# Loads on a second queue, weighted sums a step later, and the first dense groups begun early in an attention + feed-forward kernel

### Which function is being tuned?

```python
# 1. attention, 8 heads of 64: a band of |i-j| < 16, plus 24 block summaries (max of k, mean of v over 32)
k_sum = k.reshape(B, H, nb, 32, D).max(axis=3)
v_sum = v.reshape(B, H, nb, 32, D).mean(axis=3)
scores_l = where(|i-j| < 16, scale * q @ k.T, -1e9)
scores_s = scale * q @ k_sum.T + log(32)
a = softmax(concat([scores_l, scores_s]))
x = a @ concat([v, v_sum])                      # -> (2, 768, 512)
# 2. token mixing of rank 32 and a feed-forward block 512 -> 2048 -> 512
u = x + (x.T @ U @ V).T
x = u + relu(u @ w_ch1) @ w_ch2
# 3. gated block with a one-token shift
xk = mu_k * x + (1 - mu_k) * x_prev;  xr = mu_r * x + (1 - mu_r) * x_prev
out = sigmoid(xr @ w_r) * (relu(xk @ w_k)**2 @ w_v)
```

### What was edited?

Six loads of the start move from SyncE's queue to ScalarE's. The weighted sums of units 0 and 1 are both done at step 2. The means of head pairs 1, 2 and 3 are made in the scores of units 4, 6 and 9 in place of 3, 5 and 8. `spread_means(1)` and `load_q(3)` now stand ahead of the first two weight parts and of `mu`, and `load_v(4)` ahead of `spread_means(3)`. `add_mix` stands ahead of the scores of its step. At the end of batch 0's attention the product with U is cut in two, the turns of x are threaded between other products, the late products use other banks, and the first two dense groups do their first three chunks ahead of the quarter's loop.

```diff
--- before.py
+++ after.py
@@ -31,10 +31,10 @@
 PREV = [max([-1] + [j for j in range(g) if BANK[j] == BANK[g]]) for g in range(16)]
 PREV = [p if p >= 0 else max(j for j in range(16) if BANK[j] == BANK[g]) - 16 for g, p in enumerate(PREV)]
 PB, VB = 5, 6
-MEANS_AT = {1: 0, 3: 1, 5: 2, 8: 3, 11: 4, 13: 5, 16: 6, 19: 7}
+MEANS_AT = {1: 0, 4: 1, 6: 2, 9: 3, 11: 4, 13: 5, 16: 6, 19: 7}
 MEANS_COL = 2 * COLS
 UX_AT, UX_COL = {7: 0, 10: 1}, 2 * COLS + 2 * D
-UX_LATE = {2: 1, 3: 0}
+UX_LATE = {2: 0, 3: 5}
 
 PARTS_B0 = [(2, "w2", 0), (4, "w2", 1), (9, "w1", 0), (11, "w1", 1)]
 PARTS_B1 = [(1, "w2", 0), (3, "w2", 1), (5, "m2", 0), (7, "m2", 1), (9, "w1", 0), (11, "w1", 1)]
@@ -47,6 +47,11 @@
 def s_bank(v, h):
 
     return (3 if v >= NU or v % 2 == 0 else 0) + h
+
+
+def summed_at(v):
+
+    return [] if v < 2 else [0, 1] if v == 2 else [v - 1]
 
 
 def x_bank(n, c):
@@ -203,26 +208,20 @@
             load_k(0)
             load_v(0)
             load_k(1)
-            load_q(1)
             load_v(1)
-            sp.dma_start(U4[:, :, :], Um).then_inc(small_in, 16)
-            sp.dma_start(V4[:, :], V4_in).then_inc(small_in, 16)
-            load_k(2)
-            load_q(2)
-            load_v(2)
             spread_means(0)
             load_k(3)
+            spread_means(1)
+            load_q(3)
             load_part(1, w1_part(0, 0))
             load_part(2, w1_part(0, 1))
             sp.dma_start(mu[:, :, 0, :], mu_in).then_inc(small_in, 16)
-            spread_means(1)
-            load_q(3)
             load_k(4)
             load_v(3)
             spread_means(2)
             load_q(4)
+            load_v(4)
             spread_means(3)
-            load_v(4)
             load_k(5)
             load_part(3, w2_part(0, 0))
             load_part(4, w2_part(0, 1))
@@ -358,6 +357,12 @@
         def _(act):
             act.dma_start(qt[0][:, 0:4 * HALF], qT[0, :, 0:4 * HALF]).then_inc(q0_in, 16)
             act.dma_start(qt[0][:, 4 * HALF:S], qT[0, :, 4 * HALF:S]).then_inc(q_in[0], 16)
+            act.dma_start(qt[1][:, :], qT[1]).then_inc(q_in[1], 16)
+            act.dma_start(kT[2][:, :], kT_in[2]).then_inc(k_in[2], 16)
+            act.dma_start(qt[2][:, :], qT[2]).then_inc(q_in[2], 16)
+            act.dma_start(vwin[2][0:BAND, :, :], vw_in[2]).then_inc(v_in[2], 16)
+            act.dma_start(U4[:, :, :], Um).then_inc(small_in, 16)
+            act.dma_start(V4[:, :], V4_in).then_inc(small_in, 16)
 
             def exps(v):
                 for k in range(4):
@@ -550,12 +555,12 @@
                 nc.vector.tensor_tensor(u_lo[:, d, CH * c:CH * c + CH], src, w.bitcast(f32), ALU.subtract).then_inc(ulo_done, 1)
 
             block_max(0)
+            masked_max(0)
             block_max(1)
-            masked_max(0)
             masked_max(1)
             for v in range(NU):
-                if v > 0:
-                    normalise(v - 1)
+                for w in summed_at(v):
+                    normalise(w)
                 if v + 2 < NU:
                     masked_max(v + 2)
                 if v in (2, 4, 7, 9):
@@ -569,11 +574,11 @@
                         u_low(n - 2, c, bank(x_bank(n - 2, c), CH), 2 * (n - 2) + c + 1)
             split_mix(2, UX_LATE[2])
             normalise(NU - 1)
-            for n in (2, 3):
-                if n == 3:
-                    split_mix(3, UX_LATE[3])
-                for c in range(2):
-                    u_low(n, c, bank(x_bank(n, c), CH), 2 * n + c + 1)
+            for c in range(2):
+                u_low(2, c, bank(x_bank(2, c), CH), 5 + c)
+            split_mix(3, UX_LATE[3])
+            for c in range(2):
+                u_low(3, c, bank(x_bank(3, c), CH), 7 + c)
 
             def quarter(b, Q, parts):
                 D0 = 16 * Q
@@ -673,14 +678,6 @@
                     last = mm(o, al, bh, False, i == n - 1)
                 return last
 
-            def first_group(o, rows):
-                for i, (ah, al, bh, bl) in enumerate(rows):
-                    pe.wait_ge(ulo_done, 2 * i + 1)
-                    mm(o, ah, bh, i == 0, False)
-                    mm(o, ah, bl, False, False)
-                    last = mm(o, al, bh, False, i == DC - 1)
-                return last
-
             def scores(v):
                 p, u = divmod(v, UNITS)
                 q, k = qt[p % NBUF], kwin[p % 2]
@@ -761,10 +758,12 @@
                 for t in (2 * u, 2 * u + 1):
                     turn(bank(x_bank(n, t // 3), 128, 128 * (t % 3)), xnat[:, t, 128 * n:128 * n + 128], t % 3 == 0)
 
-            def u_times_x(n, at):
-                pe.wait_ge(xn_done, UNITS * n + UNITS)
+            def u_times_x(n, at, lo=0, hi=T):
+                pe.wait_ge(xn_done, UNITS * n + hi // 2)
                 pe.wait_ge(small_in, 48)
-                for t in range(T):
+                if n == PAIRS - 1:
+                    pe.wait_ge(pt_done, NU)
+                for t in range(lo, hi):
                     last = mm(bank(at, 128, UX_COL), U4[:, t, :], xnat[:, t, 128 * n:128 * n + 128], t == 0, t == T - 1)
                 return last
 
@@ -779,9 +778,11 @@
             scores(1)
             for v in range(NU):
                 n, k = divmod(v, UNITS)
-                if v > 0:
-                    times_v(v - 1)
+                for w in summed_at(v):
+                    times_v(w)
                 transpose_p(v)
+                if k == 0 and n > 1:
+                    add_mix(n - 2)
                 if k == 1 and n > 0:
                     turn_x(v - 4)
                     turn_x(v - 3)
@@ -789,16 +790,31 @@
                     turn_x(v - 3)
                 if v + 2 < NU:
                     scores(v + 2)
-                if k == 0 and n > 1:
-                    add_mix(n - 2)
             pe.wait_ge(m_done, 4 * NU)
             u_times_x(2, UX_LATE[2]).then_inc(ux_done, 1)
+            turn_x(NU - 3)
             times_v(NU - 1)
             add_mix(2)
-            for v in range(NU - 3, NU):
-                turn_x(v)
-            u_times_x(3, UX_LATE[3]).then_inc(ux_done, 1)
+            turn_x(NU - 2)
+            u_times_x(3, UX_LATE[3], 0, 4)
+            turn_x(NU - 1)
+            u_times_x(3, UX_LATE[3], 4, T).then_inc(ux_done, 1)
+
+            def first_layer(f, chunks):
+                for i in chunks:
+                    pe.wait_ge(ulo_done, 2 * i + 1)
+                    a, o = slice(128 * f, 128 * f + 128), bank(BANK[f], CH)
+                    mm(o, w_hi[:, i, a], u_hi[:, i, 0:CH], i == 0, False)
+                    mm(o, w_hi[:, i, a], u_lo[:, i, 0:CH], False, False)
+                    last = mm(o, w_lo[:, i, a], u_hi[:, i, 0:CH], False, i == DC - 1)
+                return last
+
+            pe.wait_ge(mix_ok, 3)
+            pe.wait_ge(wlo_done, 2)
+            first_layer(0, (0, 1))
             add_mix(3)
+            first_layer(0, (2,))
+            first_layer(1, (0, 1, 2))
 
             def u_times_x_b1():
                 pe.wait_ge(xn_done, 2 * NU)
@@ -833,7 +849,6 @@
                     if g < 8:
                         c, f = divmod(g, 4)
                         if Q == 0 and g == 0:
-                            pe.wait_ge(m_done, 4 * NU)
                             pe.wait_ge(vm_done, 5)
                         if Q == 0 and g == 2:
                             pe.wait_ge(yt_done, 6)
@@ -842,8 +857,10 @@
                         if g == 0:
                             pe.wait_ge(wlo_done, parts_before(b, Q))
                         a, w = slice(128 * f, 128 * f + 128), slice(CH * c, CH * c + CH)
-                        rows = [(w_hi[:, i, a], w_lo[:, i, a], u_hi[:, i, w], u_lo[:, i, w]) for i in range(DC)]
-                        last = first_group(o, rows) if Q == 0 and g == 0 else split3(o, rows)
+                        if Q == 0 and g < 2:
+                            last = first_layer(g, (3,))
+                        else:
+                            last = split3(o, [(w_hi[:, i, a], w_lo[:, i, a], u_hi[:, i, w], u_lo[:, i, w]) for i in range(DC)])
                     else:
                         c, d = divmod(g - 8, DC)
                         if g == 8:
```

### Where does the old version spend its time?

One profiled execution on the slowest core, in us unless ns is written; L12 is line 12 of the kernel. 1 busy time (PEld: TensorE's weight loads), 2 busy tenths in 40 slices (PEclk: granted clock), 3 DMA queues, 4 the chain that ended last, 5 costly groups with the idle time before them and its releaser, 6 DMA issues.

```text
span 533.9 us, 8865 instructions
## 1 busy us (share of the span) xinstructions
PE 505.5 (95%) x3576; PEld 469.4 (88%) x3576; DVE 253.4 (47%) x613; ACT 202.4 (38%) x401; POOL 27.4 (5%) x54
## 2 busy tenths in 40 slices
PE   4378899999999999999999999999999999999997
PEld 2266799999999999999999999999989989988985
DVE  3067644445545435536355353586553552562501
ACT  4156544244233324323142231555561561561410
POOL 4073100010000000000000000000000000000000
PEclk9699999999999999999999999999999999999999
DMA  8854813411202202213224132310001001001001
GB/s 276 219 147 119 238 55 112 124 35 58 88 5 80 79 3 79 78 41 119 80 84 149 42 122 80 116 42 0 1 1 60 1 1 59 1 1 59 1 0 59
DMA packets 14216, 38.89 MB, mean 73 GB/s; under 512 B 1760, under 2 KB 4192, under 8 KB 14176
## 3 DMA queue, kind: packets, MB, share of 16 engines
q1 hardware_dynamic: 13888, 37.94, 22.9%
q10 hardware_dynamic: 288, 0.39, 0.3%
HBM read 33.99 MB, written 3.15 MB: 70 GB/s over the span
## 4 chain that ended last, share of the span: by engine, by line
PE 89%; DMA 4%; DVE 3%; ACT 1%; SPq 1%; issue 1%; ACTq 0%; DVEq 0%
PE ps L663 87%; DMA vwin<-vm 2%; PE ps L732 2%; DMA qt<-in_qT 1%; DMA vwin<-in_vw 1%; PE ps L666 1%; SPq L188 1%; DVE u_lo L627 1%; ACT xa L454 1%; DVE xa L621 1%; DVE P L507 0%; DVE u_lo L550 0%; ACT m_hi L434 0%; DVE kmax L497 0%; DVE scratch L658 0%
## 5 line engine op out<-in xcount | busy, mean ns | idle before, releaser
L663 PE MATMUL ps<-u_hi,w_hi 128*128 128x384 f32 x256 | 87.5, 342 | 0.0
L663 PE MATMUL ps<-h_hi,w_hi 128*128 128x384 f32 x256 | 87.3, 341 | 0.0
L663 PE MATMUL ps<-h_hi,w_lo 128*128 128x384 f32 x256 | 86.1, 336 | 0.0
L663 PE MATMUL ps<-u_hi,w_lo 128*128 128x384 f32 x256 | 86.1, 336 | 0.0
L663 PE MATMUL ps<-h_lo,w_hi 128*128 128x384 f32 x256 | 86.0, 336 | 0.0
L663 PE MATMUL ps<-u_lo,w_hi 128*128 128x384 f32 x256 | 86.0, 336 | 0.0
L417 ACT ACTIVATE h_hi<-ps 128x384 fp32r<-128x384 f32 x64 | 31.5, 492 | 121.0 <-PE ps L663 120.8
L586 DVE SCALAR_TENSOR_TENSOR h_lo<-ps,h_hi 128x384 fp32r<-128x384 f32 x64 | 35.7, 558 | 72.2 <-ACT h_hi L417 71.6
L591 DVE TENSOR_TENSOR yT<-ps,yT 128x384 f32<-128x384 f32 x64 | 35.6, 556 | 55.2 <-PE ps L663 55.2
L663 PEld LDWEIGHTS ps<-u_hi,w_hi 128*128 128x128 f32 x256 | 48.0, 188 | 1.8 <-issue 1.6
L663 PEld LDWEIGHTS ps<-h_hi,w_hi 128*128 128x128 f32 x256 | 48.0, 188 | 1.5 <-issue 1.5
(11 more groups left out here) (88 smaller groups left out, 726.7 us busy)
## 6 DMA issues: line engine op xcount, KB each, us to landing
wraw<-in_w SPq DMA_DIRECT2D x42, 512.0 KB, 3.5
vwin<-in_vw SPq DMA_DIRECT2D x8, 580.5 KB, 7.1
kT<-in_kT SPq DMA_DIRECT2D x8, 400.0 KB, 6.1
out<-scratch SPq DMA_DIRECT2D x12, 256.0 KB, 2.0
qt<-in_qT SPq DMA_DIRECT2D x7, 384.0 KB, 7.2
vwin<-vm SPq DMA_DIRECT2D x32, 36.3 KB
U<-in_U SPq DMA_DIRECT2D x1, 384.0 KB, 9.5
V<-in_V SPq DMA_DIRECT2D x1, 384.0 KB, 10.0
```

Source lines behind the costliest of these rows:

```text
L663: return nc.tensor.matmul(o, lhsT, rhs, start=start, stop=stop)
```

### What were the times without the change?

| | before |
|---|---|
| time, median of 3 runs | 540.75 us (535.34 to 541.28) |
| the profiled execution's own time | 535.68 us |
| its span | 533.9 us |
| PE busy | 505.5 us (95%) |
| VectorE busy | 253.4 us (47%) |
| ScalarE busy | 202.4 us (38%) |
| GpSimd busy | 27.4 us (5%) |
| moved by DMA | 38.89 MB, mean 73 GB/s |
| chain that ended last | PE 89%, DMA 4%, VectorE 3% |

### What did the forecast say?

TensorE is busy without a break from about 67 us, so only the first 67 us can change. 540.75 - 4 + 4 - 2.5 + 0.5 (busier VectorE) = 538.75, given as 538 us; range 531 to 544 us.

### Faster or slower?

Slower: a run takes 1.9% more time than it did.

The changed kernel took 549.26 us (median of 4 runs, 548.99 to 551.39), against 540.77 us for the kernel before in the same comparison: a ratio of 1.0189, 95% interval 1.0119 to 1.0259. (The ratio is that of the means over all executions; the medians alone give 1.0157, or 8.5 us.) It is slower, outside the forecast range. The profiled execution took 548.99 us, its span is 547.2 us, 13.3 us more than before. TensorE's busy time is 508.0 us in place of 505.5 us, so most of the loss is idle time, and it lies at the start.

What follows compares the result with a forecast made beforehand.

Steps and rivals of the forecast that it cites:

- a balance of -4 + 4 us: Start of the kernel: 4 us gained by an earlier first spread, given back by VectorE standing still for mu.
- The wait for mu: VectorE's step 2: mu some 10 us after the second means, against about 6 us before; TensorE's step 4 some 4 us later.
- 4 us for the first spread: First spread, six loads on another queue: about 4 us in place of 7.90, weighted sums from about 18.3 us.
- The DMA share of 1.05: During the first spread: a caution that the shared DMA engines are full then; 4 us was still counted.
- the later slot: Second means made one unit later, before the second spread: the prediction gave this no term in its sum.
- the clock: TensorE's granted clock in the first 67 us: the prediction does not mention it and gave it no term.
- The way to slower: Start: mu takes 8.3 us again, units pile up on VectorE; 9 us lost against 6.5 gained, 545 us.
- GpSimd's late weight split: GpSimd at the start: its weight split waits for the later parts, a little more loss on the way to 545 us.
- The gain at the end: Idle 1.2 + 2.4 us between 40 and 60 us: earlier mixing product, threaded turns, early first layers fill perhaps 2.5 us.

### Why was the prediction wrong?

**Main cause.** The change lost 1.9% because SyncE's queue, which issues in program order, now holds a spread of block means ahead of q, two weight parts and `mu` (a small constant that VectorE needs before it goes on to the third normalisation), while those means are made only at 29.7 us, after the first weighted sums. `mu` was issued at 35.2 us and landed at 41.6 us (before: 17.5 and 25.8 us); VectorE stood 10.9 us waiting for it, and TensorE 13.7 us behind VectorE. Two runs show it from both sides: the kernel before with this order alone took 547.78 us against 538.26 us (ratio 1.0182, interval 1.0116 to 1.0248), and the changed kernel with only the second means made one unit earlier, the order kept, took 535.32 us (ratio 0.9943, interval 0.9917 to 0.9969). It takes both, late means and a queue that waits for them, so the shares of the two do not add up.

**The step that failed: a balance of -4 + 4 us up to the last weighted sum of batch 0's attention, which came out at +14.7 us.** The prediction let the first spread land 4 us earlier, let the wait for `mu` cost 4 us, and set the two against each other. Between the two traces the start of the first weighted sum moved by -0.5 us (forecast -4), the way from there to the second means by +2.6 us (forecast 0), the way from these means to unit 3's weighted sum by +8.0 us (forecast +4), and the way from there to unit 11's by +4.6 us (forecast 0). The four parts follow.

**The wait for mu: seen, and priced at half.** The prediction said that `mu` would land some 10 us after the second means, from seven issues of 0.7 us and 4 to 6 us of landing, and that VectorE and then TensorE would wait; this took 12.0 us (29.7 to 41.6), since the landing took 6.5 us. It then set these 10 us against 6 us of the kernel before, as if the weighted sum could start when `mu` landed. It started 2.5 us later: VectorE's operation on `mu` took 1.65 us in place of 0.16, and a normalisation follows it. From the means to unit 3's weighted sum it was 14.5 us in place of 6.5.

**4 us for the first spread.** These were to come because six bulk loads had left its queue, and were to pay for the stall. The spread landed 0.5 us earlier: 6.9 us from its last issue, in place of 7.9, and issued 0.5 us later. With the six loads put back on SyncE's queue the time was 548.77 us and the spread landed at 21.5 us, so the move is worth nothing. With U and V (768 KB) issued behind the spread, in one execution, it landed at 19.4 us, 5.1 us after its last issue: it waits for bytes ahead of it, on whichever queue. The DMA share of 1.05 in the trace before stood in the prediction's own text as a caution, and was given no price. The Trainium skill says this of queues (DMA: Bandwidth & Descriptors, "Issuing engines are not separate DMA queues"): DMAs of all issuing engines run on the same 16 DMA engines and interleave, and a second issuing engine saves only issue time. These two runs agree: 0.2 us between the landings with the two placings, but 1.8 us off the transfer for fewer bytes.

**A term put at nothing without a reason: the later slot.** The second means are made one unit later. The prediction moved them forward with the first spread; in fact they came 2.1 us later (29.7 against 27.6 us), behind two weighted sums in place of one. With the old order of the queue restored and all else as changed, the kernel was still slower, 542.68 us against 539.18 us (ratio 1.0080, interval 1.0046 to 1.0113), with unit 3's weighted sum at 36.8 us in place of 34.1 us and unit 6's at 50.0 us in place of 43.0 us.

**A second such term: the clock.** TensorE was granted 0.53 to 0.61 of its clock between 20 and 50 us, where the kernel before had 1.00 from 30 us on. After it had stood 13.7 us, one step (weighted sum, transposes, turns, scores and the third means) took 5.4 us at the lower level (1.2 GHz); the same step took 3.1 us at the higher (2.4 GHz) in the run with the means' slot put back: 2.3 us for that step alone. This is half of the 4.6 us between unit 3's and unit 11's weighted sums. About 0.8 us are the third means, which are now made in that step; the other 1.5 us are spread over the units behind it.

**The way to slower.** The prediction put a chance of 0.14 on slower by over 1%, and named a way to 545 us, beyond its own range: `mu` taking 8.3 us again and units piling up on VectorE. `mu` took 6.5 us, so it did not come about in that way. GpSimd's late weight split was counted as "a little more". It is the second wait behind the same spread: with `mu` moved ahead alone, 545.32 us was measured and not the 538 to 541 us that I then expected, because the weight part landed at 40.0 us, GpSimd finished V's halves at 49.2 us and the first mixing product waited for them.

**The gain at the end: right in kind, half in size.** 2.5 us were forecast for the earlier mixing product and the threaded tail of batch 0's attention, out of 3.6 us of idle time between 40 and 60 us. From the weighted sum of unit 11 to the end the kernel before took 473.6 us, the changed one 472.2 us, and those with `mu` moved, the slot put back or the old order 472.2 to 472.3 us: 1.4 us. The kernel before with the new order but the old tail took 473.7 us, so the gain goes with the tail. The idle time that the forecast counted lies ahead of unit 11's weighted sum (60.3 us), and nothing was gained there: from unit 6's to unit 11's it took 18.0 us in place of 17.3.

The sum as it was: 14.7 us later at the weighted sum of unit 11 (-0.5 + 2.6 + 8.0 + 4.6), less 1.4 us at the end, is 13.3 us, the difference of the two profiled spans. The medians differ by 8.5 us, so this split holds for the profiled pair and not for every execution.

### What carries over to other kernels?

In a queue that issues in program order, ask of each entry when its own wait ends, and then what every entry behind it is needed for: one transfer that waits for computed data holds up small constants and weights that wait for nothing. Put such an entry behind all that can go at once, or make its data earlier; here making the second means one unit earlier turned 1.9% slower into 0.6% faster. A second issuing queue did not shorten the small transfer here while the DMA engines were full (share 1.05); fewer bytes ahead of it did.

### What did the runs show of the hardware?

VectorE's small operation on `mu` (128 x 8, from and to SBUF) takes 0.16 us where GpSimd is idle when it starts (in the kernel before at 30.15 us), but 1.65 us in the changed kernel. It ends when GpSimd's operation ends. VectorE's timeline of the changed kernel, then GpSimd's:

```profile
41.65 1.65 DVE L570 TENSOR_SCALAR mu<-mu 128x8 f32<-128x8 f32 x1 [10.88 <-DMA mu<-in_mu]
```

```profile
40.94 2.34 POOL L335 TENSOR_TENSOR w_lo<-wraw,w_hi 128x1024 fp32r<-128x1024 f32 x1
```

43.30 us and 43.28 us. In the other four runs where the two met, the ends also lie within 0.04 us (with the order changed alone: 41.31 and 41.29 us). Reductions of VectorE from PSUM ran beside GpSimd's operations at their usual 0.28 us. The Trainium skill (SBUF — State Buffer, "SBUF: two separate sides") says that VectorE in a two-port mode and GpSimd share one pair of ports, which one holds for its whole instruction while the other is blocked; the traces agree with the blocking, with up to 1.97 us for a 0.16 us operation (in the run with U and V issued later); they do not show in which mode VectorE ran. It shows as a longer instruction, not as a wait.

Issues from ScalarE's queue also hold back ScalarE itself: its table load started at 4.75 us in place of 1.75 us, and its first copy at 6.05 us in place of 4.51 us, behind six more issues of about 0.47 us each.
